# Identity products in the first steps of an attention, routing and feed-forward kernel, and other steps between the routing searches

### Which function is being tuned?

```python
for t in range(S):                                   # 4 batches, 8 heads, 768 steps, head size 48
    state = f[t, :, None] * state + outer(k[t], v[t])    # f = sigmoid(f_logit)
    y[t] = q[t] @ state
x = y as rows                                        # 3072 tokens x 384
logits = x @ w_gate                                  # 8 experts
# greedy: the (token, expert) pairs by falling logit; an expert takes at most 384 tokens, a token one expert
for e in range(8):
    out[rows of e] = relu(x[rows of e] @ w1[e]) @ w2[e]      # 384 -> 1024 -> 384
h = out @ w_in                                       # 384 -> 2048
g = where(h > 0, h, exp(min(h, 0)) - 1)
return g @ w_out                                     # 2048 -> 384
```

### What does the change do?

TensorE multiplies the identity by itself into a bank that is not yet in use: 18 times before the first step, 26 times after the first turned keys, 6 times in the next step, and 18 more behind its scores. The first gathered rows are turned without products between the three tiles, behind 30 warming products in place of 20. ScalarE's casts of the next w1 begin one tile later in expert 0. The short VectorE steps between two searches write and read PSUM (in `r_ps`) where they used SBUF, and `best` is copied to PSUM first. `turn_x` waits for these steps (`best_found`), and for the compared halves in experts 0 and 1 too. The last search leaves out the steps that prepare another one.

```diff
--- before.py
+++ after.py
@@ -567,6 +567,11 @@
         def _(pe):
             pe.wait_ge(const_step, 4)
 
+            def keep_awake(products):
+
+                for _ in range(products):
+                    nc.tensor.matmul(xr_ps[:, 0, :], ident[:], ident[:], start=True, stop=True)
+
             def turned(pb, c, bank, start, reused):
 
                 pe.wait_ge(xt_ready, number(pb, c, 1, 1))
@@ -649,10 +654,15 @@
                 if 2 <= s <= tiles and (o - 2) % per_batch < CARRY:
                     pb, c = at(b, o, 2)
                     turned_keys(pb, c, s == 2)
+                if s in (2, 3):
+                    keep_awake(26 if s == 2 else 6)
                 if 3 <= s:
                     pb, c = at(b, o, 3)
                     scores(pb, c, s == 3)
-
+                if s == 3:
+                    keep_awake(18)
+
+            keep_awake(18)
             run_steps(pe, step, tiles + 2)
             end = batches - 1
             from_state(end, 4, False)
@@ -874,9 +884,7 @@
         sure = sb("sure", [P, tiles])
         first_rhs = sb("first_rhs", [P, tiles, 2 * TT, 2], BF16)
         hit_sums = sb("hit_sums", [P, 2, experts])
-        closing = sb("closing", [P, experts])
         turn_max = sb("turn_max", [P, 1])
-        earlier = sb("earlier", [P, experts])
         tie_here = sb("tie_here", [P, tiles], BF16)
         tie_earlier = sb("tie_earlier", [P, tiles])
         left = sb("left", [P, experts])
@@ -923,6 +931,9 @@
         offset_ps = r_ps[:, 80:81]
         ids_ps = r_ps[:, 96:96 + 2 * TT]
         best_ps = r_ps[:, 512 - tiles:512]
+        weighed_ps = r_ps[:, 0:tiles * experts].rearrange("p (t e) -> p t e", e=experts)
+        first_ps = r_ps[:, tiles * experts:tiles * experts + tiles]
+        earlier, closing, cap8 = [r_ps[:, tiles * (experts + 1) + i * experts:tiles * (experts + 1) + (i + 1) * experts] for i in range(3)]
         reach_quad = r_ps[:, 80:80 + 4 * experts]
         ids_pair = r_ps[:, 256:256 + 8 * TT]
 
@@ -948,6 +959,7 @@
         sums_done = sem("sums_done")
         expert_known = sem("expert_known")
         list_ready = sem("list_ready")
+        best_found = sem("best_found")
         w1_loaded = sem("w1_loaded")
         w2_loaded = sem("w2_loaded")
         w1_upper = sem("w1_upper")
@@ -1235,7 +1247,7 @@
                         read_g(k, 1)
                     elif kind == "g":
                         read_g(k, m, not routing)
-                        raise_at = 7 if start else 6
+                        raise_at = 8 if start else 6
                         if routing and raise_at <= m < raise_at + PIECES:
                             raise_first(k + 1, m - raise_at)
                         if routing and raise_at + PIECES <= m < raise_at + 2 * PIECES:
@@ -1327,9 +1339,8 @@
             def turn_first_x():
                 pe.wait_ge(w_out_upper, 1)
                 pe.sem_inc(pe_turn, 1)
-                keep_warm(20)
+                keep_warm(30)
                 for t in range(TT):
-                    keep_warm((0, 5, 2)[t])
                     pe.wait_ge(gathered[t], 16)
                     pe.sem_inc(pe_turn, 1)
                     for m in range(KD):
@@ -1340,7 +1351,9 @@
 
             def turn_x(k, m, bank):
                 if m == 0:
-                    if 1 < k < experts - 2:
+                    if k + 1 < experts:
+                        pe.wait_ge(best_found, k + 1)
+                    if k + 1 < experts - 1:
                         pe.wait_ge(hit_ready, marks_till(k + 1, 2))
                     for t in range(TT):
                         pe.wait_ge(gathered[t], k * 16 + 16)
@@ -1559,16 +1572,20 @@
             def begin(r):
                 steps["now"] = 0
                 steps["r"] = r
-                begin_tiles(v, then, logits, consts, scan, slice(0, tiles), False)
-
-            def compare_halves(copied=True):
-                if copied:
-                    then(v.tensor_copy(best_ps, best[:]))
-                else:
-                    steps["now"] += 1
-                    dve.sem_inc(chain, 1)
+                each_best = best_ps.unsqueeze(2).to_broadcast(ALL3)
+                then(v.tensor_reduce(best[:], logits[:], AX.X, ALU.max))
+                then(v.tensor_copy(best_ps, best[:]))
+                then(v.tensor_tensor(weighed_ps, logits[:], each_best, ALU.is_equal))
+                then(v.tensor_tensor(weighed_ps, weighed_ps, by_expert(turn), ALU.mult))
+                then(v.tensor_reduce(first_ps, weighed_ps, AX.X, ALU.max))
+                then(v.tensor_tensor(first_ps, first_ps, open_tok[:], ALU.mult))
+                v.tensor_copy(first[:], first_ps)
+                then(v.tensor_tensor(held[:], by_expert(turn), first_ps.unsqueeze(2).to_broadcast(ALL3), ALU.is_equal))
+                dve.sem_inc(best_found, 1)
+
+            def compare_halves():
                 for half in range(2):
-                    compare_first(v, consts, scan, slice(half * tiles // 2, (half + 1) * tiles // 2), best_ps if copied else None).then_inc(hit_ready, 1)
+                    compare_first(v, consts, scan, slice(half * tiles // 2, (half + 1) * tiles // 2), best_ps).then_inc(hit_ready, 1)
 
             def search(r, slot, before_y=None, k=None, last=False):
                 steps["r"] = r
@@ -1628,8 +1645,9 @@
                 else:
                     then(v.tensor_tensor(line[:], prefix[:], order_mask[:], ALU.bitwise_xor))
                 t = line[:, 0:1].bitcast(F32)
-                v.scalar_tensor_tensor(out=over_line[:, 0], in0=best[:], scalar=t, in1=open_tok[:], op0=ALU.is_ge, op1=ALU.mult)
-                then(v.scalar_tensor_tensor(out=over_line[:, 1], in0=best[:], scalar=t, in1=open_tok[:], op0=ALU.is_gt, op1=ALU.mult))
+                best_here = best[:] if fresh else best_ps
+                v.scalar_tensor_tensor(out=over_line[:, 0], in0=best_here, scalar=t, in1=open_tok[:], op0=ALU.is_ge, op1=ALU.mult)
+                then(v.scalar_tensor_tensor(out=over_line[:, 1], in0=best_here, scalar=t, in1=open_tok[:], op0=ALU.is_gt, op1=ALU.mult))
                 both = [P, 2, tiles, experts]
                 v.tensor_tensor(tie_at, over_line[:, 0], over_line[:, 1], ALU.subtract)
                 v.tensor_tensor(held_over[:], held[:].unsqueeze(1).to_broadcast(both), over_line[:].unsqueeze(3).to_broadcast(both), ALU.mult).then_inc(hit_ready, 1)
@@ -1723,16 +1741,18 @@
                     dve.wait_ge(stored, r * (TT * 16) + -(TT * 16))
                 v.tensor_copy(ids[slot][:], ids_f[:]).then_inc(list_ready, 1)
 
+                if last:
+                    return
                 then(v.tensor_scalar(open_tok[:], own[:], 0.0, None, ALU.is_equal))
-                v.tensor_scalar(earlier[:], turn[:], turn_max[:, 0:1], None, ALU.is_gt)
-                then(v.tensor_scalar(closing[:], turn[:], turn_max[:, 0:1], None, ALU.is_equal))
-                then(v.tensor_scalar(tmp8[:], closing[:], -2.0 * FAR, FAR, ALU.mult, ALU.add))
-                then(v.tensor_tensor(logits[:], logits[:], by_expert(tmp8), ALU.min))
+                v.tensor_scalar(earlier, turn[:], turn_max[:, 0:1], None, ALU.is_gt)
+                then(v.tensor_scalar(closing, turn[:], turn_max[:, 0:1], None, ALU.is_equal))
+                then(v.tensor_scalar(cap8, closing, -2.0 * FAR, FAR, ALU.mult, ALU.add))
+                then(v.tensor_tensor(logits[:], logits[:], by_expert(cap8), ALU.min))
                 then(v.tensor_tensor(tmp8[:], hit_sums[:, 0], hit_sums[:, 1], ALU.subtract))
-                then(v.tensor_tensor(tmp8[:], tmp8[:], earlier[:], ALU.mult))
-                then(v.tensor_tensor(rem[:], left[:], tmp8[:], ALU.subtract))
-                then(v.tensor_scalar(tmp8[:], closing[:], 1e9, None, ALU.mult))
-                then(v.tensor_tensor(rem[:], rem[:], tmp8[:], ALU.max))
+                then(v.tensor_tensor(cap8, tmp8[:], earlier, ALU.mult))
+                then(v.tensor_tensor(rem[:], left[:], cap8, ALU.subtract))
+                then(v.tensor_scalar(cap8, closing, 1e9, None, ALU.mult))
+                then(v.tensor_tensor(rem[:], rem[:], cap8, ALU.max))
                 if is_first(r):
                     steps["of_first"] = steps["now"]
                 elif isinstance(r, int) and r == 1:
@@ -1744,7 +1764,7 @@
                 if not last:
                     begin(k + 2)
                     if not (isinstance(k, int) and k + 2 == experts - 1):
-                        compare_halves(not start)
+                        compare_halves()
                 dve.wait_ge(lo_made, k * NT + MH + (12 if start else 6 if last else 10))
                 if start:
                     lower_first(k + 1, [0])
```

### Where does the old version spend its time?

How to read it: one execution, slowest core, us unless ns; L and a number is a source line. 1 busy time by engine, 2 the same in 40 slices (tenths; PEclk the granted TensorE clock), 3 DMA queues, 4 the chain that set the end, 5 groups by cost and what they waited for, 6 DMA issues and landing times.

```text
span 826.6 us, 17567 instructions
## 1 busy us (share of the span) xinstructions
PE 775.5 (94%) x5914; PEld 736.9 (89%) x5914; DVE 483.2 (58%) x1137; ACT 465.2 (56%) x980; POOL 535.0 (65%) x500
## 2 busy tenths in 40 slices
PE   2999997289998999999999999999999999999995
PEld 2888886289998999999999999999999999999995
DVE  6699998785686477347745873586366516330001
ACT  5587775252674267527742874377337735753653
POOL 8688882668767467636853785288528854954652
PEclk9999999589999999999999999999999999999998
DMA  6676784140040041004100410040004004100000
GB/s 195 170 214 200 199 304 173 35 158 1 18 165 1 29 154 30 2 29 153 30 2 29 154 30 14 17 164 20 30 4 170 10 30 153 29 2 30 1 1 29
DMA packets 33738, 65.66 MB, mean 79 GB/s; under 512 B 4560, under 2 KB 20944, under 8 KB 33280
## 3 DMA queue, kind: packets, MB, share of 16 engines
q1 hardware_dynamic: 27072, 50.36, 18.9%
q0 software_dynamic: 3136, 9.64, 3.6%
q10 hardware_dynamic: 3456, 4.72, 1.6%
HBM read 55.26 MB, written 9.44 MB: 78 GB/s over the span
## 4 chain that ended last, share of the span: by engine, by line
PE 85%; POOL 4%; DVE 3%; issue 3%; ACT 2%; DMA 2%; SPq 0%; ACTq 0%; DVEq 0%; POOLq 0%
PE o_ps L1457 8%; PE o_ps L1459 8%; PE o_ps L1458 7%; PE m_ps L1437 6%; PE m_ps L1441 6%; PE m_ps L1445 6%; PE a_ps L635 3%; PE y_ps L602 3%; PE o_ps L1397 3%; PE m_ps L1379 3%; PE xr_ps L578 3%; PE m_ps L1377 3%; PE o_ps L1399 3%; PE o_ps L1398 3%; PE m_ps L1380 3%; PE y_ps L592 3%
## 5 line engine op out<-in xcount | busy, mean ns | idle before, releaser
L1079 POOL TENSOR_TENSOR t_lo<-whole,t_hi 128x384 fp32r<-128x384 f32 x190 | 213.5, 1125 | 85.6 <-ACT t_hi L1164 83.7
L1107 POOL TENSOR_TENSOR whole<-whole,below 128x384 f32<-128x384 f32 x126 | 139.7, 1109 | 132.8 <-ACT below L1183 132.2
L1457 PE MATMUL o_ps<-w_out_hi,t_hi 128*128 128x384 f32 x378 | 130.9, 346 | 0.3 <-POOL t_lo L1079 0.2
L1459 PE MATMUL o_ps<-w_out_hi,t_lo 128*128 128x384 f32 x378 | 127.6, 337 | 0.0
L1458 PE MATMUL o_ps<-w_out_low,t_hi 128*128 128x384 f32 x378 | 125.7, 332 | 0.0
L1437 PE MATMUL m_ps<-y_hi,w_in_hi 128*128 128x384 f32 x288 | 99.4, 345 | 0.0
L1441 PE MATMUL m_ps<-y_hi,w_in_low 128*128 128x384 f32 x288 | 96.7, 336 | 0.0
L1179 ACT ACTIVATE whole<-m_ps 128x384 f32<-128x384 f32 x96 | 46.9, 489 | 63.7 <-PE m_ps L1445 62.5
L1183 ACT ACTIVATE below<-below 128x384 f32<-128x384 f32 x128 | 67.3, 525 | 16.8 <-ACT below L1180 0.8
L1163 ACT ACTIVATE whole<-m_ps 128x384 f32<-128x384 f32 x48 | 23.6, 492 | 92.5 <-PE m_ps L1377 82.7
L1457 PEld LDWEIGHTS o_ps<-w_out_hi,t_hi 128*128 128x128 f32 x378 | 71.0, 188 | 2.1 <-issue 1.4
(11 more groups left out here) (268 smaller groups left out, 1895.2 us busy)
## 6 DMA issues: line engine op xcount, KB each, us to landing
w_raw<-w SPq DMA_DIRECT2D x16, 1536.0 KB, 6.4
f_in<-f_t SPq DMA_DIRECT2D x48, 96.0 KB, 2.3
k_in<-k_t SPq DMA_DIRECT2D x48, 96.0 KB, 2.3
q_in<-q_t SPq DMA_DIRECT2D x48, 96.0 KB, 2.3
v_in<-v_rows SPq DMA_DIRECT2D x24, 192.0 KB, 2.6
x_scratch<-x_row ACTq DMA_DIRECT2D x24, 192.0 KB, 2.4
w_in_raw<-w_in SPq DMA_DIRECT2D x1, 3072.0 KB, 13.0
w_out_raw<-w_out SPq DMA_DIRECT2D x1, 3072.0 KB, 21.7
```

The costliest lines, as they stand in the source:

```text
L1079: nc.gpsimd.tensor_tensor(t_lo[n % RING][:], whole[n % 3][:], t_hi[n % RING][:], ALU.subtract).then_inc(lo_made, 1)
L1107: nc.gpsimd.tensor_tensor(tile[:], tile[:], below[m % 2][:], ALU.subtract).then_inc(g_made, 1)
L1457: nc.tensor.matmul(o_ps[t][:], hi[:, rows], w_out_hi[:, m, :], start=(m == 0), stop=False)
L1459: ins = nc.tensor.matmul(o_ps[t][:], lo[:, rows], w_out_hi[:, m, :], start=False, stop=(m == MI - 1))
```

### How fast was the old version?

| | |
|---|---|
| time, median of 3 runs | 824.45 us (824.23 to 825.49) |
| profiled execution | 828.42 us, its span 826.6 us |
| TensorE matmul busy | 775.5 us (94%) |
| VectorE busy | 483.2 us (58%) |
| ScalarE busy | 465.2 us (56%) |
| GpSimd busy | 535.0 us (65%) |

### What did the forecast say?

The prediction took TensorE to bound the kernel, on 85% of the chain, so that expert 0's start and the few waits inside it count. Its sum, 824.45 - 4.5 - 0.8 - 0.7 = 818.45 us, gave 818.4 us, between 815.8 and 822.4.

### Faster or slower?

Change in run time: -0.42%.

The changed kernel takes 822.3 us (median of 10 runs, 821.76 to 822.88), where the kernel before took 824.97 us beside it. The medians are 2.7 us apart. The ratio is 0.9958, with a 95% interval of 0.9941 to 0.9975, so 0.4% faster; it goes by means (822.35 us against 825.93 for the ten timings of the kernel before), which are 3.6 us apart.

A forecast was written before the change was run, and what follows sets the result against it.

The forecast's parts named there:

- third term: Between searches: VectorE steps from PSUM should not stretch, and later casts and earlier lower parts may save some; -0.7 us.
- first term: First steps: identity products in idle time raise TensorE's clock, shortening slow work from 18.51 to 30.36 us; -4.5 us.
- way to the other side: First steps: clock stays slow through identity products, the 26 push later work back about 3 us; 826.3 us, slower 0.05.
- Second term: First turn before expert 0: seven products go from between the tiles, 1.7 us, of which part is kept; -0.8 us.

### Why the prediction came true in its range, and for other reasons

The prediction was 818.4 us, between 815.8 and 822.4. Measured are 822.3 us, a ratio of 0.9958. The direction was right and the time is 0.1 us inside the range, but none of the three terms of its sum was right in size, and that the sum still came near is luck. It started from 824.45 us, a time of the lower group. Step by step in the medians: the products made that 826.17 us (+1.7, forecast -4.5), the way of turning changed nothing (forecast -0.8), and the casts and the steps between searches brought 822.3 us (-3.9, forecast -0.7). The third term, too small, covered half of what the first was wrong by.

**Main cause of the gain: ScalarE's later casts of w1 and VectorE's steps with one operand in PSUM, together, 3.9 us.** TensorE waits for the gathered rows of expert 1, and GpSimd issues the gathers between its subtractions. Two things make the third gather late, and each is enough alone. With ScalarE's casts begun in tile 7 of expert 0, ScalarE waits 4.5 to 5.1 us for w1 and GpSimd falls behind. Begun in tile 8, they wait 1.4 to 1.9 us, but then VectorE's two large comparisons meet GpSimd's subtractions and gathers, and from SBUF they hold them up. Four kernels with the same identity products show it (the first also has the old turn, which is worth nothing):

| casts in; steps and comparisons from | kernel, us | from expert 0's first w_in product to expert 1's, us | from the same to the third gather, us | wait for rows, us |
|---|---|---|---|---|
| tile 7, SBUF | 826.17 | 85.59 | 39.67 | 1.4 |
| tile 8, SBUF | 825.55 | 84.61 | 40.45 | 1.6 |
| tile 7, PSUM | 824.44 | 83.75 | 39.52 | 1.4 |
| tile 8, PSUM (the changed kernel) | 822.3 | 81.80 | 37.45 | none |

With only the two large comparisons of expert 0 put back to SBUF, the changed kernel took 824.93 us and waited 1.6 us: most of what the steps are worth beside the later casts lies in these two. The casts alone gain 0.6 us here (about 1 us on the kernel before), the steps alone 1.7, both 3.9. Against the lower group of the kernel before, near 824.7 us, 1.5 us of this is lost again to the identity products, which leaves the 2.4 us measured. In the trace of the kernel before the comparisons came behind the third gather and did not hold it up; there it was late by the casts. GpSimd and then VectorE in that trace:

```profile
245.03 1.18 POOL L1059 DMA_INDIRECT x_rows<-x_scratch,ids  x1 [0.16 <-ACT below L1183]
```

```profile
245.45 4.22 DVE L100 TENSOR_TENSOR slot_hot<-best,limit 128x1536 bf16<-128x1536 f32 x2
```

**First term: the identity products, forecast -4.5 us.** They do what was expected of the clock: the first turned keys take 0.55 us in place of 0.98. (The prediction called 2.08 against 1.16 us for the same scores the ratio of the two clock levels; it is 1.8, where the levels stand as 2 to 1. Its working used the measured 1.8.) But the prediction put their cost at nothing, as they were to fill idle time, and never priced one at the fast level. (Its way to the other side put the 26 at 7 us at the slow level; they took 5.98 at the fast one. At the slow level one takes about 0.45 us, five in the first 2.27 us, so that 26 would take near 12 us, an estimate.) One takes 0.23 us, and 26 do not fit into the 4 us between the first and the second turned keys. The prediction left the first output products at 18.51 us, behind VectorE's masks; they moved to 22.14, and the attention ended 1.8 us sooner than in the trace before, not 4.5. With 14, 4 and 9 products in place of 26, 6 and 18 the kernel took 819.15 us: 3.15 us was lost to the length of the products, and the other engines do not take it back.

**What the first term was measured against.** The prediction read one trace, in which TensorE stays slow until 30 us, as what always happens, and took the gain from it off a time of the other group. In a trace with the same attention (the kernel before with the later casts alone) the clock rose at about 22 us, and the first search started 4.0 us sooner. The kernel before so takes near 824.7 or near 828.3 us. The products alone made it 826.17 us each time (825.87 to 827.0): 2.1 us better than the one, 1.5 us worse than the other, ratio 0.9999. As they stand the products bought an even time and no speed.

**Second term: the first rows turned in one go, forecast -0.8 us.** With the old turn the kernel took 822.47 us, so the term is nil. The step that failed is that starting expert 0 sooner by the turn alone brings the end forward. Counted from the first search product, expert 0 started at 38.2 us in the trace before, where the rows landed late, and at 37.3 to 37.5 us with the rows turned in one go; so far the forecast saving is there. But where the rows landed early, the old turn started it at 37.0 to 37.1 us, sooner than the new one. And by expert 0's first product with w_in neither is left: it comes 66.1 us after the first search product in all four traces with the short steps in SBUF, and 66.4 us in all five with them in PSUM, whichever way the rows were turned. In the changed kernel TensorE waits 1.1 us in between for a low part of GpSimd, whose subtractions for w_out had begun only 1.4 us sooner (175.74 in place of 177.13) where expert 0 had started 2.7 us sooner. The 0.3 us between 66.1 and 66.4 are what the steps in PSUM cost here.

**Third term: between searches and casts, forecast -0.7 us.** The step that failed says of the gathered rows, for which TensorE waits 1.5 us, "which these steps do not bring earlier", and adds of the casts only that they "may save some". With the casts where they were, the steps indeed leave the wait (1.4 us); with the later casts, they take it away. The prediction saw the stretched VectorE steps (2.57 us for 0.36) as VectorE's own loss, off the path. It did not ask what the same meeting does to GpSimd, nor whether the later casts would move GpSimd's work into it. In the trace with the comparisons from SBUF, GpSimd's subtraction takes 2.62 us in place of 1.02 and the gather behind it 2.37 in place of 1.03; the third gather goes out at 245.02 us in place of 241.50, 0.6 us of which came from earlier stages, and TensorE waits for it. VectorE's own loss was not off the path either: with the casts in tile 7 and all steps in SBUF, TensorE waits 0.8 us for VectorE's low part of x, and not at all with the steps in PSUM. The Trainium skill, page "SBUF — State Buffer", section "SBUF: two separate sides", says that VectorE with two SBUF inputs and a GpSimd instruction that reads SBUF take one port pair in turns, each for a whole instruction. The trace agrees: the subtraction takes 2.62 us beside two SBUF operands, 1.02 us beside one in PSUM, and the second comparison takes 2.58 us in place of 1.76, longer by most of the subtraction.

**The strongest way to the other side**, a clock that stays slow through the products, did not happen in any run. What happened is its milder half: the products pushed the second turned keys back by 2.2 us at the fast level.

**Small rest.** In the five traces with the short steps in PSUM the stretch from expert 1's w_in products to the end is 534.2 to 534.6 us, and in the four with them in SBUF 535.5 to 535.7 us: 1.1 us over the later experts. Which of the steps makes it was not tried.

### What carries over to other kernels?

Before filling idle time of an in-order engine, price one filler at the level of the clock that it is to bring about, and count how many fit into each gap: 27 products in place of 50 behind the first 18 kept the clock as well and gave 3.15 us more. Where VectorE and GpSimd work at the same time, a stretched instruction on one side is a sign to look at the other: moving one operand of two large VectorE comparisons to PSUM gave 2.6 us, through the gathers that GpSimd issues beside and behind them. With the casts in their old place the wait for those rows would have stayed: where two causes each make the same transfer late, a trace shows one of them, and taking away either alone leaves the wait. And time the kernel before often enough to see whether it has more than one group of times before a gain is read off one trace of it.

### What did the runs show of the hardware?

How long TensorE stays at 1.2 GHz at the start differs from one execution to the next of the same work: until about 22 us in one trace and about 30 us in another, of two kernels that differ only behind the attention, which is 4.0 us at the end of the attention. The level is read here from the length of the same products (sixteen scores in 2.08 or 1.16 us); the profile's own row of the granted clock stands at 1.00 from 0 to 30 us in both traces and does not show it. With the 18 products ahead of the first step it was at 2.4 GHz before 9 us in all seven traces that have them (it still rose sooner in some than in others, and the first search product of the six with the same products came at 137.11 to 138.44 us), and the times of the changed kernel lay in one group (821.76 to 822.88 us). The Trainium skill, page "TensorE: Matmul & The Clock Gate", section "What's actually happening", says that the number of slow matmuls at the start of the same kernel varies from run to run; the two groups of times here, near 824.7 and 828.3 us, agree.

A 128x128 float32 product of the identity takes about 0.23 us at the fast level when many follow each other (26 in 5.98 us, 14 in 3.30 us) and about 0.45 us at the slow one. GpSimd's issue of an indirect transfer is held up by VectorE just as its arithmetic is (2.37 us in place of 1.03).
